# The last head pair of an attention stage: PSUM places, order and column split of its closing products

### What is the reference?

```python
def _attn_ref(q, k, v, tau):
    scores = scale * np.matmul(q, k.transpose(0, 1, 3, 2))
    thresh = np.max(scores, axis=-1, keepdims=True) - tau
    scores = np.where(scores >= thresh, scores, -1000000000.0)
    scores = scores - np.max(scores, axis=-1, keepdims=True)
    attn = np.exp(scores)
    attn = attn / (np.sum(attn, axis=-1, keepdims=True) + 1e-09)
    return np.matmul(attn, v).astype(np.float32)
...
    x = np.ascontiguousarray(attn_out.transpose(0, 2, 1, 3)).reshape(B * S, H * D)
    x = _moe_ref(x=x, **moe_kwargs)     # top-1 of 8 experts: relu(x @ w1[e]) @ w2[e], times the gate
    return _moe2_ref(x=x, **moe2_kwargs)  # h = x @ w_in; (h - tanh(h)) @ w_out
```

### What was edited?

Three things, all of the last pair alone.

1. **PSUM places.** The last five turns write into banks where no scores are any more: `turn(NU-3)` bank 0, `turn(NU-2)` bank 2, `turn_tail(NU-2)` bank 3, `turn(NU-1)` bank 4, `turn_tail(NU-1)` bank 5, and none of the five waits for a copy of the one before. The part 1 product of the last pair goes to bank 1, its `back` to bank 6.
2. **TensorE's order and the split.** The loop ends with `p == PAIRS - 1`, and the rest of the last pair is written out. `weigh_last` makes the part 1 product in 256 columns (units 4 to 7) and then in 64 (unit 8); the first key block of the 256 comes ahead of `turn(NU-1)`.
3. **VectorE's order.** Both `reciprocals` of the last pair come ahead of `scale_rows(15, 0)`.

```diff
+    LAST_TURNS = {(NU - 3, False): 0, (NU - 2, False): 2, (NU - 2, True): 3, (NU - 1, False): 4, (NU - 1, True): 5}
+    LAST_OUTS, LAST_BACKS = 1, 6
...
+        def turn_place(n, tail=False):
+            return ps[:, LAST_TURNS[(n, tail)] if (n, tail) in LAST_TURNS else 6, :]
+        def outs_place(p, part):
+            return ps[:, LAST_OUTS if (p, part) == (PAIRS - 1, 1) else 7, :]
+        def backs_place(p, part):
+            return ps[:, LAST_BACKS if (p, part) == (PAIRS - 1, 1) else 7, :]
...
-                if turns_of(n):
+                if turns_of(n) and (n, False) not in LAST_TURNS:
                     pe.wait_ge(pT_ready, turns_of(n))
...
             def turn_tail(n):
-                pe.wait_ge(pT_ready, tails_turned(n) - 1)
-                mm = pe.transpose(turn_bank[:, 0:P], both_tails(n), ident[:, :])
+                if (n, True) not in LAST_TURNS:
+                    pe.wait_ge(pT_ready, tails_turned(n) - 1)
+                mm = pe.transpose(turn_place(n, tail=True)[:, 0:P], both_tails(n), ident[:, :])
...
+            def weigh_last(cols, js):
+                p = PAIRS - 1
+                if js[0] == 0:
+                    pe.wait_ge(pT_ready, tails_turned(NU - 2 if cols.start == 0 else NU - 1))
+                if cols.start == 0 and js[0] == 0:
+                    pe.wait_ge(v_landed[p % 2], 64 * (p // 2 + 1))
+                for j in js:
+                    for a in range(2):
+                        r = slice(a * D, (a + 1) * D)
+                        mm = pe.matmul(outs_place(p, 1)[r, cols], v_in[:, p % 2, j, r],
+                                       pT_b[:, a * JT + j if j < JT else 2 * JT, cols],
+                                       start=(j == 0), stop=(j == KT - 1))
+                if js[-1] == KT - 1 and cols.start:
+                    mm.then_inc(oT_psum, 1)
...
-            for p in range(PAIRS + 1):
+            for p in range(PAIRS):
...
+            turn(NU - 3)
+            turn(NU - 2)
+            turn_tail(NU - 2)
+            back(PAIRS - 1, 0)
+            weigh_last(slice(0, 2 * P), (0,))
+            turn(NU - 1)
+            turn_tail(NU - 1)
+            weigh_last(slice(0, 2 * P), (1, 2, 3, 4))
+            weigh_last(slice(2 * P, 2 * P + HALF), (0, 1, 2, 3, 4))
+            back(PAIRS - 1, 1)
...
-                if past:
+                if past and now:
                     scale_rows(p - 1, 0)
...
                 if past:
                     reciprocals(p - 1, JT, 2 * JT, 2)
+                if past and not now:
+                    scale_rows(p - 1, 0)
```

More of the change, by code:

```diff
@@ L884, in turn @@
                 for j in range(JT):
-                    mm = pe.transpose(turn_bank[:, j * P:(j + 1) * P], probs_of(n)[:, k0 + j * P:k0 + (j + 1) * P],
+                    mm = pe.transpose(turn_place(n)[:, j * P:(j + 1) * P], probs_of(n)[:, k0 + j * P:k0 + (j + 1) * P],
                                       ident[:, :])
@@ L917, in back @@
                 for x, rows in enumerate(tiles):
-                    mm = pe.matmul(out_and_back[:, x * 2 * HX:(x + 1) * 2 * HX], rows, back_w[:, p % HP, :],
+                    mm = pe.matmul(backs_place(p, part)[:, x * 2 * HX:(x + 1) * 2 * HX], rows, back_w[:, p % HP, :],
                                    start=True, stop=True)
@@ L1178, in scale_rows @@
                 heads = rec[:, part * JT:(part + 1) * JT].rearrange("p (t h) -> p t h", h=2).unsqueeze(3)
-                backs = out_and_back[:, 0:4 * HX].rearrange("p (t c) -> p t c", t=2)
+                backs = backs_place(p, part)[:, 0:4 * HX].rearrange("p (t c) -> p t c", t=2)
                 dve.wait_ge(x_psum, backs_of(p, part) + 1)
@@ L1190, in scale_rows @@
                     r = slice(HALF * (b % 2), HALF * (b % 2 + 1))
-                    tail = out_and_back[r, 4 * HX:6 * HX]
+                    tail = backs_place(p, part)[r, 4 * HX:6 * HX]
                     dve.tensor_copy(x_sb[r, FULL + b // 2, g * P:(g + 1) * P], tail[:, 0:P])
@@ L1512, in copy_turned @@
                     dst = pT[:, w % 2 * JT:(w % 2 + 1) * JT, at:at + P]
-                    src = turn_bank.rearrange("p (j n) -> p j n", j=JT)
+                    src = turn_place(n).rearrange("p (j n) -> p j n", j=JT)
                 else:
                     dst = pT[:, 0:2 * JT, at:at + HALF].rearrange("p (a j) n -> p a j n", a=2)
-                    src = turn_bank.rearrange("p (j a n) -> p a j n", j=JT, a=2)
+                    src = turn_place(n).rearrange("p (j a n) -> p a j n", j=JT, a=2)
                 act.activation(dst, src, ACT.Copy).then_inc(pT_ready, 1)
@@ L1523, in copy_turned_tail @@
                 if w < 2 * JT:
-                    cp = act.activation(pT[:, 2 * JT, at:at + P], turn_bank[:, 0:P], ACT.Copy)
+                    cp = act.activation(pT[:, 2 * JT, at:at + P], turn_place(n, tail=True)[:, 0:P], ACT.Copy)
                 else:
@@ L1527, in copy_turned_tail @@
                         r = slice(a * HALF, (a + 1) * HALF)
-                        cp = act.activation(pT[r, 2 * JT, at:at + HALF], turn_bank[r, r], ACT.Copy)
+                        cp = act.activation(pT[r, 2 * JT, at:at + HALF], turn_place(n, tail=True)[r, r], ACT.Copy)
                 cp.then_inc(pT_ready, 1)
@@ L1533, in copy_outs @@
                 n = (2 * P, 2 * P + HALF)[part]
-                act.activation((oT_a, oT_b)[part][:, 0:n], out_and_back[:, 0:n], ACT.Copy).then_inc(oT_ready, 1)
+                act.activation((oT_a, oT_b)[part][:, 0:n], outs_place(p, part)[:, 0:n], ACT.Copy).then_inc(oT_ready, 1)
             act.dma_start(tau_in[:, :], tau.rearrange("(o a) -> o a", o=1).to_broadcast([P, 1])).then_inc(s_tau, 16)
```

### What does the profiler show before the change?

One profiled execution on the slowest core, in us unless ns is written; L12 is line 12 of the kernel. 1 busy time (PEld: TensorE's weight loads), 2 busy tenths in 40 slices (PEclk: granted clock), 3 DMA queues, 4 the chain that ended last, 5 costly groups with the idle time before them and its releaser, 6 DMA issues.

```text
span 1095.2 us, 18401 instructions
## 1 busy us (share of the span) xinstructions
PE 1046.0 (96%) x5908; PEld 870.1 (79%) x5909; DVE 674.7 (62%) x1378; ACT 469.6 (43%) x943; POOL 784.4 (72%) x793
## 2 busy tenths in 40 slices
PE   6999999999984999999999999999999999999997
PEld 5767777777662788888888888889989999999995
DVE  5777777777765132322224225987877878778774
ACT  5777777777753112222222223433333333333332
POOL 5788888666631776977899802878878788787885
PEclk9999999999997899999999999999999999999999
DMA  6453554533582554634564521010000100000000
GB/s 119 117 136 98 142 153 108 136 92 85 131 298 97 193 202 156 233 126 179 179 222 168 212 79 55 1 30 10 20 30 20 39 10 20 29 20 11 10 20 29
DMA packets 100295, 110.01 MB, mean 100 GB/s; under 512 B 64704, under 2 KB 64704, under 8 KB 99712
## 3 DMA queue, kind: packets, MB, share of 16 engines
q1 hardware_dynamic: 84752, 79.15, 24.6%
q10 hardware_dynamic: 12352, 19.73, 5.3%
q0 software_dynamic: 3120, 10.24, 2.5%
HBM read 68.01 MB, written 27.32 MB: 87 GB/s over the span
## 4 chain that ended last, share of the span: by engine, by line
PE 80%; POOL 5%; DVE 5%; issue 4%; ACT 3%; DMA 1%; SPq 0%; POOLq 0%; ACTq 0%; DVEq 0%
PE ps L1083 17%; PE ps L1098 16%; PE ps L1064 12%; PE ps L1042 11%; PE ps L906 7%; PE ps L885 6%; PE ps L871 5%; PE ps L1052 2%; PE ps L892 1%; POOL x_sorted L760 1%; PE ps L918 1%; POOL k_low L656 1%; ACT pT_b L1517 1%; PE ps L1031 1%; PE ps L1074 1%
## 5 line engine op out<-in xcount | busy, mean ns | idle before, releaser
L1098 PE MATMUL ps<-ring,gT 128*128 128x512 f32 x864 | 216.7, 395 | 2.9 <-DVE gT L1356 2.8
L1098 PEld LDWEIGHTS ps<-ring,gT 128*128 128x128 f32 x864 | 159.6, 188 | 33.9 <-DVE gT L1356 3.5
L800 POOL TENSOR_SCALAR x_sb<-h_sq 128x384 f32<-128x384 f32 x96 | 149.3, 1555 | 8.1
L1064 PE MATMUL ps<-ring,hT 128*128 x600 | 143.1, 394 | 1.0 <-DVE hT L1356 0.9
L1042 PE MATMUL ps<-ring,xT 128*128 x600 | 143.1, 394 | 0.9 <-DVE xT L1356 0.8
L609 POOL TENSOR_TENSOR ring<-x_sb,ring 128x2048 fp32r<-128x2048 f32 x30 | 138.1, 4603 | 2.5
L1167 DVE SCALAR_TENSOR_TENSOR probs<-ps,thresh,probs 128x576 f32<-128x576 f32 x144 | 115.6, 812 | 38.7 <-ACT probs L1498 25.3
L797 POOL TENSOR_SCALAR poly<-h_sq 128x384 f32<-128x384 f32 x96 | 59.3, 618 | 104.3 <-ACT h_sq L1649 94.5
L1042 PEld LDWEIGHTS ps<-ring,xT 128*128 128x128 f32 x600 | 111.2, 189 | 23.3 <-issue 1.5
L1064 PEld LDWEIGHTS ps<-ring,hT 128*128 128x128 f32 x600 | 110.8, 188 | 23.7 <-issue 1.5
L871 PE MATMUL ps<-k_hl,q_dup 128*128 128x288 f32 (+1 forms) x640 | 117.5, 314 | 4.4 <-issue 3.2
(11 more groups left out here) (179 smaller groups left out, 1591.6 us busy)
## 6 DMA issues: line engine op xcount, KB each, us to landing
x_sb<-in_moe_w_dram SPq DMA_DIRECT2D x26, 1024.0 KB, 6.1
q_dup<-q_dup SPq DMA_DIRECT2D x30, 288.0 KB, 3.7
x_sorted<-y_sb ACTq DMA_DIRECT2D x1, 6425.0 KB, 27.4
y_ranked<-y_sb ACTq DMA_DIRECT2D x25, 256.5 KB, 3.9
xs<-x_sorted ACTq DMA_DIRECT2D x22, 257.0 KB, 2.8
k_hl<-k_low SPq DMA_DIRECT2D x30, 160.0 KB, 2.4
v_in<-in_v_dram SPq DMA_DIRECT2D x32, 128.0 KB, 2.6
raw_early<-in_moe_w_dram SPq DMA_DIRECT2D x16, 256.0 KB, 3.1
```

The costliest lines, as they stand in the source:

```text
L800: pool.tensor_scalar(is_large[:, b, :], h_sq[:, b, :], T_SQ, None, ALU.is_ge).then_inc(large_ready, 1)
L1064: mm = pe.matmul(psO[:, 0, :], hT[:, px, c * P:(c + 1) * P], ring[:, bass.ds(lo + (pw * SLOT + DC * F + c * DM), DM)], start=(c == 0 and p ...
L1098: mm = pe.matmul(out_bank(j), gT[:, b % 2, px, j * P:(j + 1) * P], ring[:, at:at + DM], start=(b == 0 and px + pw == 0), stop=(b == NB - 1 ...
```

### What were the times without the change?

| what | before |
|---|---|
| median of 3 runs | 1100.63 us (1099.92 to 1721.77) |
| the profiled execution | 1097.21 us |
| its span, first to last instruction | 1095.2 us |
| mean granted TensorE clock | 0.987 of full |
| PE busy | 1046.0 us, 96% of the span |
| chain that ended last, by engine | PE 80%, POOL 5%, DVE 5%, issue 4%, ACT 3%, DMA 1% |

### What was expected?

TensorE bounds the whole; in the attention's tail the chain alternates between engines. About 1.3 us of clock plus overlapped turns, copies and products, less 0.34 for splitting, gave 4.55 off 1100.63: 1096.1 us, range 1092.7 to 1099.5.

### Did it help?

Faster: a run takes 0.57% less time than it did.

| what | before | changed |
|---|---|---|
| median, first comparison (5 runs each) | 1099.92 us | 1092.54 us |
| ratio, 95% interval | | 0.9943 [0.9924, 0.9963] |
| median, repeated beside later kernels (17 and 6 runs) | 1098.52 us | 1093.07 us |
| ratio, 95% interval | | 0.9955 [0.9941, 0.9968] |
| profiled execution, and its span | 1097.21, 1095.2 us | 1092.04, 1090.1 us |

The changed kernel is about half a per cent faster: 4.9 us by the repeated ratio, 6.3 by the first, 5.1 between the two spans. The forecast was 1096.1 us, 4.55 less.

A forecast was written before the change was run, and what follows sets the result against it.

The forecast's parts named there:

- The turns: Tail of the attention, last five turns: without the wait on bank 6 TensorE is free at 332.17 us, first product at 333.28.
- The clock: Last product with v: upper clock holds where before it fell to 1.2 GHz; about 1.3 of the 4.55 us gain.
- The products: Last product with v: 2.46 us for twenty instructions of 256 columns, 0.87 for 64, last result at 337.34 us.
- Rival A: 64-column pass: weight loads set its pace at 2.2 us, gain 3.2 us, time 1097.4 us; 15 in 100.
- What follows: From the last scaling on: routing, scatter and item loads start earlier, 0.9 us of cover at down(1), the gain stays.
- D: After routing's earlier start: a later load or the scatter against DMA traffic takes all the gain, 1100.6 us; 5 in 100.
- B: First items: clock comes back no earlier, 2.3 us lost, 0.9 covered; gain 3.2, time 1097.5 us; 11 in 100.
- E: First items: clock stays at 1.2 GHz through them, 18.9 us more, 1119.5 us; 5 in 100.
- C: Unit 8's division: reciprocals or divide_tail come no earlier, turn(NU-1) starts 1.1 us later; gain 3.4, 1097.2 us; 4 in 100.
- The base: Whole kernel: the 4.55 us gain was taken off before's median of 1100.63 us, giving 1096.1.

The follow-up runs named there:

- the banks alone: Changed kernel with before's TensorE order, one 320-column pass and late reciprocals, only the banks kept: turn_tail(NU-4) to first routing step 10.87 us, ratio to before 0.9993.
- one turn bank: Changed kernel with the last five turns in bank 6 again, last back in bank 0: turn_tail(NU-4) to first routing step 11.51 us, ratio to before 0.9983.
- late reciprocals: Changed kernel with the reciprocals back behind scale_rows(15, 0): turn_tail(NU-4) to first routing step 9.58 us, ratio to before 0.9961.
- the narrow pass twice: Changed kernel with the 64-column pass made twice, the second over the first: turn_tail(NU-4) to first routing step 9.04 us, ratio to before 0.9961.
- the kernel with the turn first: Changed kernel with turn(NU-1) and turn_tail(NU-1) ahead of the whole 256-column product: turn_tail(NU-4) to first routing step 8.03 us, ratio to before 0.9944.

### Why was the prediction right?

**The turns** went as forecast: first product 2.12 us after the stretch's start (forecast 2.21), `turn(NU-1)` 2.71 (2.70), GpSimd's scaling at 0.57 (0.60). The two copies in one row took 1.09 us for 512 columns each, as the row from the items had said. Which wait would be next was right as well: taking the reciprocals back makes the division last, by 1.1 us.

**The clock** was put at 1.3 us, and the kernel before with TensorE's gaps filled measures 1.33. The prediction called the low window the middle of the product. In fact the clock had fallen at about 337.0 us, ahead of the product, and it was back at 340.4, when some 2.7 of its 4.25 us had gone. What makes it fall is not settled by these runs: with the banks alone TensorE was idle for 1.50 and 0.91 us ahead of the product, with one turn bank four times for 0.46 to 0.78 us, and in both the clock stayed at 1.00. The prediction presumed that it would hold in the changed kernel, and it did in both profiles (1.00 from 330 to 338.2 us); how close that was, the runs don't say.

**The products** are the term that was mis-sized. From the first product behind `turn(NU-1)` to the last result I had 3.02 us; it took 2.53. I had priced twenty instructions of 256 columns at 2.46 and of 320 at 2.99 from chain rows, each of which runs from a first start into another line's start and carries that switch, 0.15 us a row. So each of the two prices per instruction, 0.123 and 0.150, has 0.015 too much in it. The line through them had the right slope (0.0265 for 64 columns) and put the surplus on the narrow pass too: 0.044 in place of 0.029, 0.29 us over twenty. The other 0.2 are the sixteen instructions over 256. The switch itself is real and belongs to the hand-over: from the first product to the products behind the turned tail it was 1.28 us, where I had 1.04. In all the stretch came to 8.46, not 8.77: 0.09 less up to the first product, 0.24 more to the products behind the turned tail, 0.49 less to the last result, 0.03 more from there. Rival A, a dear narrow pass, is out: 0.58 us, below even the low end of 0.87. So is the price drawn from the Trainium skill ("TensorE: Matmul & The Clock Gate", section "LDWEIGHTS (loading the stationary operand)"), 53 ns a load and an estimated 1.07 us for twenty: here twenty loads with their matmuls took 0.58, and the measurement decides.

**What follows** held: TensorE's restart (360.35 to 355.01), the first scatter (352.06 to 346.74) and `down(1)` (390.88 to 385.64) moved by 5.34, 5.32 and 5.24 us, so D did not happen. In B's place, the changed kernel's clock came back at the items in the half microsecond from 358.5 us (granted 0.70), some 3.7 us after the restart at 355.0 and much as before, and `down(1)` still waited 1.02 us for its data. E did not happen, and C is excluded by GpSimd's row. One thing that B and E leave out: ahead of the restart both kernels already have TensorE make products and sixteen transposes that nothing reads, busy 4.1 us in a row (355.2 to 359.3 before, 349.9 to 354.0 changed) at a granted clock of 0.50 throughout, and then a gap of 1.0 us. So the 3.85 us from the restart to the rise is no measure of how much work raises the clock.

**The base** was too high, and by more than the terms of the stretch were off. The three runs shown had a median of 1100.63; over all comparisons 57 runs of before (without the one of 1721.77) have one of 1098.3. Taken from there, 4.55 less is 1093.8; with the stretch's measured 4.86 it is 1093.5, and the two medians of the changed kernel are 1092.54 and 1093.07. That is most of why the first lies just outside the range at its low end; the last 0.4 to 0.9 us are not accounted for.

Open: why before scatters over 5 us (1095.1 to 1100.63) and the changed kernel over 2. The clock takes part: in both profiles of before the granted clock was 0.83 over 310 to 320 us, behind an idle gap of TensorE from 309.5, and in both of the changed kernel it was 1.00 there; with the banks alone, with late reciprocals and with the narrow pass twice it was 0.66, and in the other seven profiles 0.83. The stretch starts later where it was lower: at 330.6 us with 1.00, at 330.7 to 331.2 with 0.83, at 331.8 to 332.3 with 0.66. That is up to 1.6 us. The gap lies ahead of every edit here, and the kernel with the turn first, which is the changed kernel up to its last turns, had 0.83, so these differences are not the change's. The 0.45 us by which the changed kernel's profile was ahead at the stretch fit in here. The Trainium skill's statement that the monitor runs free of the kernel's start (same page, section "What's actually happening") fits such a difference between kernels that are alike up to there, but no run here tests it. Which executions it strikes was not tried.

### What carries over to other kernels?

Where a chain runs to and fro between two engines through one buffer, count the hand-overs, give each its own place from whatever has just come free, and ask at once what is late next: a second move (here the reciprocals) can be worth nothing alone and a microsecond behind the first. In a tail like this TensorE's idle gaps can be paid twice, as gaps and as the lower clock in the product after them (they were in before, not with the banks alone), and dummy transposes in the gaps are a cheap way to measure the second part. To price a form of matmul, difference two kernels or two forms, since a chain row also holds the switch to the next line.

### What did the runs show of the hardware?

A matmul of 64 moving columns by 64 columns of weights, two column halves of the array in turn, costs 0.029 us an instruction in fp32, although its weight load is shown as 133 to 138 ns long. The loads overlap each other and the matmuls, down to that size, as line 935 of the changed kernel shows by form:

```profile
L935 PEld LDWEIGHTS ps<-pT_b,v_in x40: 133/137/138, 332.7 to 336.3; 128*64 128x64 f32 x40
L935 PE MATMUL ps<-pT_b,v_in x40: 219/300/430, 332.7 to 336.3; 128*64 128x256 f32 x20, 128*64 128x64 f32 x20
```

Its shortest matmul, 219 ns, is the 220 that the prediction had drawn down from 379 and 433.

The starts of the single records say why the price is the columns over 2.4 GHz. The two heads' instructions of one key block start 7 ns apart, in different halves of the array's columns, and run side by side. At the upper clock such a pair follows the last one after 0.216 us for 256 columns (334.503 and 334.510, then 334.719 and 334.726), after 0.269 for 320 and after 0.058 for 64. A full-width fp32 transpose of 128 columns has no partner and follows the last one after 0.109 us. All four intervals are twice the columns over 2.4 GHz, and 2 to 5 ns: so 0.108 us is half of a pair, not the time of one instruction. At the lower clock, in the kernel before, the pairs stand apart in the rows of the weight loads, 0.53 us for 320 columns:

```profile
338.19 0.24 PEld L906 LDWEIGHTS ps<-pT_b,v_in 128*64 128x64 f32 x2 [0.30 <-issue]
338.73 0.24 PEld L906 LDWEIGHTS ps<-pT_b,v_in 128*64 128x64 f32 x2 [0.30 <-issue]
```

A change between these pairs and full-width transposes shows in the starts too. The last pair before a transpose holds 0.32 us in place of 0.22 (333.010 to 333.327), and the first pair behind the transposes 0.27 (334.021 to 334.288). These 0.10 and 0.05 are the switch which each chain row carried into the prediction's prices.
